# Rebuilding the stage between attention and experts, and filling TensorE's waits there with products of ones

## The diff under test

All engines now run one block: attention, middle, experts, with no common end between the first two. The SBUF layout is made anew: all eight `s_w1` are loaded during attention, `s_w2` loads begin when attention's last sums are done, and an expert pair's third chunks (64 rows each) share one 128-row chunk, so that the slot layer's first product takes 80 instead of 96 matmuls. Before the first unit, only the first pair of `m_w1` is multiplied, for expert 0 and directly in stacked form (`first_a`). All 64 units of expert 0 are written out; the four pairs' `a` (`pair_a`), the gate's maximum and the Sinkhorn steps stand between them. The results of expert 0's first six blocks are copied unweighted to `acc`, and GpSimd multiplies them by the gate after the last Sinkhorn step. `keep_busy` puts products of ones into free PSUM banks at ten places. `middle_pool` also splits expert 1's `w2`.

The core of the diff, with changes of indentation left out:

```diff
+    def keep_busy(pe, n, dst, blocks=4):
+        for _ in range(n):
+            pe.matmul(dst[:, 0:blocks * P], ones[:, :], ones[:, :].unsqueeze(1).to_broadcast([P, blocks, P]), start=True, stop=True)
...
             turn_x(NG - 2)
+            keep_busy(pe, 4, bank[0], 2)
             turn_x(NG - 1)
+            keep_busy(pe, 1, bank[0], 2)
             logits(NC - 1)
+            keep_busy(pe, 1, bank[0], 2)
             turn_logits(NC - 1)
...
+    def row_base(i):
+        return 5 + 6 * i
+    SUM_STEP = {row_base(i) + 3: i for i in range(SINKHORN)}
+    SUM_READ = {row_base(i) + 5: i for i in range(SINKHORN)}
+    RAW_BLOCKS = 6
...
+    def middle_sp(sp):
...
+        sp.wait_ge(sem("sums_ready"), NG)
+        for e in range(3):
+            second_layer(e)
+        sp.wait_ge(sem("y_ready"), NG)
+        for e in range(3, 6):
+            second_layer(e)
         sp.wait_ge(sem("slots_in_ready"), 1)
-            second_layer(1)
-            second_layer(2)
-            for e in range(3, NE):
-                sp.wait_ge(sem("first_done"), e - 1)
+        for e in range(6, NE):
             second_layer(e)
+        sp.wait_ge(sem("first_done"), 1)
         sp.dma_start(raw[0][:, :, :], m_w2[0]).then_inc(sem("raw_in0"), 16)
-            for e in range(2):
-                sp.wait_ge(sem("first_done"), RING + e)
-                main_w1(sp, e, m_slot[e])
-            for e in range(2, 5):
-                sp.wait_ge(sem("second_done"), e)
-                main_w1(sp, e, m_slot[e])
...
+        sp.wait_ge(sem("first_done"), 3)
+        main_w1(0)
+        for pair in range(1, NE // 2):
+            sp.wait_ge(sem("second_done"), 2 * pair)
+            main_w1(pair)
+        sp.dma_start(raw[1][:, :, :], m_w2[1]).then_inc(sem("raw_in1"), 16)
         sp.wait_ge(sem("a_ready"), 1)
+        load_a(sp, 1, 0)
...
     def middle_pe(pe):
+        keep_busy(pe, 3, bank[0], 2)
+        pe.wait_ge(sem("lmax_steps"), NC + 2)
         pe.transpose(bank[0][0:NSLOT, 0:P], lmax[:, :], ident[:, :]).then_inc(sem("lmax_turned"), 1)
+        keep_busy(pe, 2, bank[4], 2)
         pe.wait_ge(sem("diag_ready"), 1)
         pe.matmul(bank[1][:, 0:NSLOT], ones[0:NSLOT, :], diag[:, :], start=True, stop=True).then_inc(sem("lmax_spread"), 1)
+        keep_busy(pe, 3, bank[4], 2)
...
+        keep_busy(pe, 2, bank[4], 2)
         pe.wait_ge(sem("si_ready"), 1)
...
+        keep_busy(pe, 2, bank[4], 2)
         pe.wait_ge(sem("si_band_ready"), 1)
+        for pair in range(NE // 2):
+            for c in range(5):
+                e = 2 * pair + c // 2
+                band = si_band[:, c % 2, BAND * e:BAND * e + NSLOT] if c < 4 else si_band3[:, BAND * pair:BAND * pair + NSLOT]
                 for i in range(4):
...
+        def first_a(half):
+            for c in range(NK):
+                last = pe.matmul(bank[3 + half][:, :], soT[:, c, :, :].rearrange("k r s -> k (r s)"),
+                                 m_w1_t[0][:, (0, 1, 4)[c], half * HALF:(half + 1) * HALF], start=c == 0, stop=c == NK - 1)
+            last.then_inc(sem("a0_done"), 1)
...
+        def pair_a(pair):
+            pe.wait_ge(sem(f"m_w1_in{pair}"), 64)
+            for c in range(NK):
                 for i in range(4):
+                    par, half = i // 2, i % 2
+                    last = pe.matmul(a_bank(pair)[NSLOT * i:NSLOT * (i + 1), :], soT[:, c if c < 2 else 2 + par, 0, :],
+                                     m_w1_t[pair][:, 2 * par + c if c < 2 else 4, half * HALF:(half + 1) * HALF],
                                      start=c == 0, stop=c == NK - 1)
...
+        for n in range(N_UP):
+            tb, j = n // FJ, n % FJ
+            if n in SUM_STEP:
+                i = SUM_STEP[n]
+                pe.wait_ge(sem("lo_done"), n + 1)
                 pe.wait_ge(sem("cols_part"), i + 1)
+                pe.matmul(col_sums(i), ones[:, :], pcol_part[:, :], start=True, stop=True).then_inc(sem("cols_summed"), 1)
+            if n + 2 < N_UP:
+                up(pe, 0, 0, (n + 2) // FJ, (n + 2) % FJ)
...
+            down(pe, 0, 0, tb, tb % 2, j)
...
+            if j == 4 and tb < NE // 2:
+                if tb >= 1:
+                    pe.wait_ge(sem("acc_done"), TPB * tb)
+                pair_a(tb)
...
     def middle_dve(dve):
...
+        for n in range(N_UP):
+            tb, j = n // FJ, n % FJ
+            if n in SUM_READ:
+                dve.wait_ge(sem("hi_done"), n + 1)
+                col_read(SUM_READ[n])
+            low_hidden(dve, n, j)
...
             for i in range(SINKHORN):
+                if n == row_base(i):
+                    row_sums(i)
+                if n == row_base(i) + 1:
+                    row_scale(i)
+                if n == row_base(i) + 2:
+                    col_part(i)
+                if n == row_base(i) + 5:
+                    col_scale(i)
+            if 2 <= j < 2 + TPB and tb >= 1:
...
+                collect_first(tb - 1, j - 2)
+            if j == 6 and tb < NE // 2:
+                low_a(tb)
+        dve.wait_ge(sem("acc_zero"), 1)
+        dve.wait_ge(sem("acc_scaled"), RAW_BLOCKS)
```

More of the change, by code:

```diff
@@ new lines, in attention_sp, with load_o, load_group @@
+    def attention_sp(sp):
+        load_gate(sp, 0, 0, T)
+        def load_o(phase):
+            lo, hi = PHASES[phase]
+            sp.dma_start(x[:, :, :].rearrange("p (b c) d -> p b (c d)", c=NC)[:, :, lo * DM:hi * DM],
+                         o_nat[:, :, lo:hi, :].rearrange("b p c d -> p b (c d)")).then_inc(sem(f"o_in{phase}"), 16)
+        def load_group(i):
+            slot, g = i % SLOTS, tile_of(i)
+            for par in range(2):
+                src = qk_t[g, par, :, :].rearrange("d (x n) -> d x n", x=3)[:, 0:3 - par:2 - par, :]
+                sp.dma_start(qk[slot][LOW * par:LOW * par + D, :, :, :].rearrange("d x n t -> d x (n t)"), src)\
+                  .then_inc(sem(f"qk_in{slot}"), 16)
+            sp.dma_start(nt[slot][:, :], nat[g, :, :]).then_inc(sem(f"nat_in{slot}"), 16)
+        sp.wait_ge(sem("pads_zero"), 1)
+        load_group(0)
+        load_gate(sp, 0, T, S)
+        load_o(0)
+        sp.wait_ge(sem("pads_zero"), SLOTS)
+        for i in range(1, SLOTS):
+            load_group(i)
+        n = DM // P
+        for dst, src in ((phis, phi), (wgs, w_gate)):
+            sp.dma_start(dst[:, 0:n, :], src[0:n * P, :].rearrange("(c p) s -> p c s", p=P)).then_inc(sem("gate_weights_in"), 16)
+            sp.dma_start(dst[0:DM - n * P, n, :], src[n * P:DM, :]).then_inc(sem("gate_weights_in"), 16)
+        load_o(1)
+        for i in range(NG):
+            if i + SLOTS < NG:
+                sp.wait_ge(sem("sums_ready"), i + 1)
+                if i < NCS:
+                    sp.wait_ge(sem("share_ready"), i + 1)
+                load_group(i + SLOTS)
+            if i == 3:
+                load_o(2)
+            e, k = i // NK, i % NK
+            k0, ks = KCH[k]
+            if e == NE // 2 and k == 0:
+                sp.wait_ge(sem("rows_split"), 6)
+                sp.wait_ge(sem("cols_turned"), 2)
+            dst = s_w1_t[e // 2][:, 2 * (e % 2) + k, :] if k < 2 else s_w1_t[e // 2][LOW * (e % 2):LOW * (e % 2) + ks, 4, :]
+            sp.dma_start(dst, s_w1[e, k0:k0 + ks, :]).then_inc(sem("s_w1_early"), 16)
@@ new lines, in attention_pool, with mask, weigh_values, fade_state @@
+    def attention_pool(pool):
+        pool.memset(ones[:, :], 1.0).then_inc(sem("ones_ready"), 1)
+        pool.memset(ident[:, :], 0.0).then_inc(sem("ident_zero"), 1)
+        pool.wait_ge(sem("ident_zero"), 1)
+        pool.affine_select(out=ident[:, :], in_=ident[:, :], compare_op=ALU.not_equal, fill=1.0, base=0,
+                           pattern=[[-1, P]], channel_multiplier=1).then_inc(sem("ident_ready"), 1)
+        pool.memset(qk[0][:, 0, :, :], 0.0).then_inc(sem("pads_zero"), 1)
+        pool.memset(gmask[:, :], 1.0).then_inc(sem("mask_ones"), 1)
+        pool.wait_ge(sem("mask_ones"), 1)
+        pool.memset(gmask[:, :].rearrange("p (c t) -> p c t", t=T)[:, :, 0:1], 0.0).then_inc(sem("mask_ready"), 1)
+        for i in range(1, SLOTS):
+            pool.memset(qk[i][:, 0, :, :], 0.0).then_inc(sem("pads_zero"), 1)
+        for b in range(B):
+            pool.memset(state[b][:, :, :, :], 0.0).then_inc(sem("state_zero"), 1)
+        def mask(i):
+            for a in range(2):
+                pool.wait_ge(sem("exp_ready"), 2 * i + a + 1)
+                pool.affine_select(out=decay[i % 2][:, a, :, :], in_=decay[i % 2][:, a, :, :], compare_op=ALU.is_ge,
+                                   fill=0.0, base=0, pattern=[[0, PAIRS], [1, T]], channel_multiplier=-1)\
+                    .then_inc(sem("decay_ready"), 1)
+        def weigh_values(i):
+            if i >= NCS:
+                return
+            pool.wait_ge(sem("decay_ready"), 2 * i + 2)
+            pool.wait_ge(sem(f"nat_in{i % SLOTS}"), nat_landed(i))
+            if i >= 2:
+                pool.wait_ge(sem("share_ready"), i - 1)
```

(295 more changed lines are left out.)

1274 lines of the change are left out of this document (535 added, 739 removed).

## What the kernel has to compute

```python
def _moe_ref(x, phi, w1, w2):            # x: attention's output, 3072 x 320
    logits = x @ phi                     # 32 slots, 4 for each of 8 experts
    d = softmax of logits over tokens;  c = softmax of logits over slots
    slot_input = (d.T @ x).reshape(8, 4, 320)
    for e in range(8):
        h = np.maximum(slot_input[e] @ w1[e], 0.0)      # w1[e]: 320 x 1024
        slot_out[e] = h @ w2[e]                         # w2[e]: 1024 x 320
    return c @ slot_out                                 # 3072 x 320

def _moe2_ref(x, w_gate, w1, w2):        # x: the output of _moe_ref
    logits = x @ w_gate
    P = np.exp(logits - logits.max())
    for _ in range(8):                   # Sinkhorn
        P /= P.sum(1, keepdims=True) + 1e-09
        P /= P.sum(0, keepdims=True) + 1e-09
        P *= N / E
    for e in range(8):
        out += P[:, e:e + 1] * (np.maximum(x @ w1[e], 0.0) @ w2[e])
    return out
```

## Baseline

| | |
|---|---|
| median of 3 runs | 1020.42 us (1018.6 to 1036.8) |
| profiled execution: its own time, its span | 1020.29 us, 1018.6 us |
| TensorE busy, mean granted clock | 983.0 us (97%), 0.971 |
| VectorE, ScalarE, GpSimd busy | 524.6, 315.5, 168.0 us |
| DMA moved | 72.42 MB, mean 71 GB/s |

### One profiled run, no edit

How to read it: one execution, slowest core, us unless ns; L and a number is a source line. 1 busy time by engine, 2 the same in 40 slices (tenths; PEclk the granted TensorE clock), 3 DMA queues, 4 the chain that set the end, 5 groups by cost and what they waited for, 6 DMA issues and landing times.

```text
span 1018.6 us, 19281 instructions
## 1 busy us (share of the span) xinstructions
PE 983.0 (97%) x7229; PEld 912.0 (90%) x7229; DVE 524.6 (52%) x1113; ACT 315.5 (31%) x643; POOL 168.0 (16%) x154
## 2 busy tenths in 40 slices
PE   6999997978999999999999999999999999999998
PEld 3688884335899999999999999999999999999998
DVE  4877775235544445554444455444444554444454
ACT  2434321011333333333333333333333333333332
POOL 3387652032300110030003000300110030000000
PEclk7999997877999999999999999999999999999999
DMA  6587663897100200020002001000200020000111
GB/s 196 162 276 208 194 189 101 355 296 213 61 0 0 73 1 0 1 73 1 0 6 66 0 0 46 26 0 0 72 0 0 0 72 0 0 0 20 39 39 58
DMA packets 24042, 72.42 MB, mean 71 GB/s; under 512 B 3712, under 2 KB 7552, under 8 KB 21952
## 3 DMA queue, kind: packets, MB, share of 16 engines
q1 hardware_dynamic: 23712, 71.46, 22.5%
q10 hardware_dynamic: 288, 0.39, 0.1%
HBM read 63.72 MB, written 3.93 MB: 66 GB/s over the span
## 4 chain that ended last, share of the span: by engine, by line
PE 80%; DMA 2%; DVE 1%; issue 0%; ACT 0%; DVEq 0%; SPq 0%
PE bank L783 22%; PE bank L784 22%; PE bank L782 22%; PE bank L772 9%; DMA w_more<-in_m_w 2%; PE bank L1074 2%; PE bank L1120 1%; PE bank L1093 1%; PE bank L1041 1%; PE bank L1160 0%; DVE acc L890 0%; DVE pcol_part L1269 0%; PE bank L1058 0%; DVE prob L1280 0%; DVE psum_rows L1259 0%
## 5 line engine op out<-in xcount | busy, mean ns | idle before, releaser
L796 DVE SCALAR_TENSOR_TENSOR h_lo<-bank,h_hi 128x384 fp32r<-128x384 f32 x512 | 285.4, 558 | 383.2 <-ACT h_hi L791 383.2
L783 PE MATMUL bank<-w_lo,h_hi 128*128 128x320 f32 x1536 | 475.1, 309 | 0.0
L784 PE MATMUL bank<-w_hi,h_lo 128*128 128x320 f32 x1536 | 474.6, 309 | 0.0
L782 PE MATMUL bank<-w_hi,h_hi 128*128 128x320 f32 x1536 | 474.1, 309 | 0.0
L791 ACT ACTIVATE h_hi<-bank 128x384 fp32r<-128x384 f32 x512 | 251.3, 491 | 517.3 <-PE bank L772 517.3
L782 PEld LDWEIGHTS bank<-w_hi,h_hi 128*128 128x128 f32 x1536 | 289.4, 188 | 0.0
L784 PEld LDWEIGHTS bank<-w_hi,h_lo 128*128 128x128 f32 x1536 | 289.2, 188 | 0.0
L783 PEld LDWEIGHTS bank<-w_lo,h_hi 128*128 128x128 f32 x1536 | 288.2, 188 | 0.0
L772 PE MATMUL bank<-cT,a_buf 128*128 (+1 forms) x512 | 173.8, 340 | 0.4 <-DVE h_lo L796 0.4
L890 DVE SCALAR_TENSOR_TENSOR acc<-bank,prob,acc 128x320 f32 (+1 forms) x192 | 103.9, 542 | 3.0 <-PE bank L784 2.9
L868 POOL CAST w_hi<-raw 128x2560 fp32r<-128x2560 f32 x7 | 16.3, 2323 | 539.1 <-DMA raw<-in_m_w 451.1
(11 more groups left out here) (162 smaller groups left out, 463.5 us busy)
## 6 DMA issues: line engine op xcount, KB each, us to landing
s_w<-in_s_w SPq DMA_DIRECT2D x8, 1280.0 KB, 9.1
raw<-in_m_w SPq DMA_DIRECT2D x8, 1280.0 KB, 5.9
nat<-in_nat SPq DMA_DIRECT2D x24, 372.0 KB, 5.2
qk<-in_qk_t SPq DMA_DIRECT2D x48, 160.0 KB
w_ring<-in_s_w SPq DMA_DIRECT2D x14, 512.0 KB, 5.3
w_more<-in_m_w SPq DMA_DIRECT2D x5, 1024.0 KB, 19.9
out<-acc SPq DMA_DIRECT2D x8, 480.0 KB, 2.8
w_ring<-in_m_w SPq DMA_DIRECT2D x3, 1024.0 KB, 16.4
```

Of the source, the lines that this page charges most:

```text
L782: pe.matmul(dst, h_hi[j % HBUF][:, cols], w2_hi[par][:, j, :], start=j == 0, stop=False)
L783: pe.matmul(dst, h_hi[j % HBUF][:, cols], w2_lo[par][:, j, :], start=False, stop=False)
L784: last = pe.matmul(dst, h_lo[j % HBUF][:, cols], w2_hi[par][:, j, :], start=False, stop=j == FJ - 1)
L796: dve.scalar_tensor_tensor(h_lo[j % HBUF][:, :], bank[6 + j % 2][:, 0:TB], 0.0, h_hi[j % HBUF][:, :].bitcast(F32), ALU.max, ALU.subtract). ...
```

## A guess before measuring

TensorE, fully busy in 512 expert units, bounds the kernel from about 251 us; the virtual start moves to 235, 16 us earlier: 1020.4 - 16 = 1004 us. Range: 8 in 10 between 996 and 1013 us.

## Timing with the edit

The edit saved 1.5% of the run time.

The changed kernel takes 1004.03 us (median of 4, 1002.62 to 1005.76) against 1019.75 us of the kernel before: a ratio of 0.985, 95% interval 0.9827 to 0.9874, 15.7 us. The profiled execution, the quickest of the four (1002.62 us), has a span of 1000.9 us and a mean granted TensorE clock of 0.991.

The account below looks back on a forecast made before the run.

Parts of the forecast that it names:

- Where the gain can lie: Before about 251 us: from there 512 expert units at 1.49 us, 763 us, keep TensorE fully busy at full clock.
- The loads as the last wait: Before the experts: 11.8 MB at 344 GB/s to about 197 us, then 2.6 MB at 264 GB/s to about 207.
- From the pair to the first unit: After the first pair's loads: 6 us of wide products, some 4 us of rounding and gate logits; unit 0 near 217.
- The six wide products: Behind the first pair's loads, before unit 0: each about four times 0.25 us, so 6 us.
- The price in the first expert: Inside expert 0: 12 us narrow products, about 3 us column sums, about 3 us stalls and slow clock.
- the narrow products of `a`: Inside the first expert: 48 products at 0.25 us, 12 us.
- the column sums: Inside the first expert: eight of them, about 3 us.
- stalls and clock: Inside the first expert: short stalls with a slow clock at the start, about 3 us.
- The way to slower: Expert 0's 64 units: VectorE, with Sinkhorn steps between them, falls behind 0.6 us each, 38 us, giving 1042 us.
- The products of ones: They stand in waits and cost or give a few microseconds.

## Afterwards

### Why the prediction was right, and which terms were off

The forecast was 1004 us, 16 us earlier than before, and 1004.03 us was measured. **The main cause of the outcome is that the weights which the first unit waits for land 24.5 us earlier: at 205.1 us, while the kernel before waited for such weights until 229.6.** About 2 of the 24.5 us are lost between this landing and the first unit, and 5 to work that now stands between the first expert's units. That this landing sets the time was shown by moving it alone. With the slot layer's second weights loaded only from near 170 us on instead of from 162, the pair landed 6.0 us later and the kernel took 1010.0 us. With all four pairs of weights wanted first, the units began 31.9 us later and the kernel took 1034.4 us.

How the 24.5 us divide is shown only in part. In the kernel before, the first pair landed at 219.7 us and the second, which its first unit also wanted, at 229.6: wanting one pair saves these 9.9 us by the trace, and no run tried it alone (wanting all four is more than the kernel before did). The first pair itself lands 14.6 us earlier. Of this the run with the later loads shows 6.0. The rest was not tried: in the kernel before one more first-layer load of 1.31 MB stood ahead, and the DMA engines were held back from 178 to 188 us (share 0.75 and 0.72, now 1.01).

- *Where the gain can lie.* The forecast put all of it before the steady units, since 672 products in 100 us bound the rest. The steady stretch is unchanged at 672, and the end moved by 17.7 us in the profiles: the units begin 22.7 us earlier, less the 5 us.
- *The loads as the last wait.* The forecast called them eight loads, all wanted before expert 0. Eight is right for the two loads of each of four experts, so for two pairs of weights and not all four; the sum doesn't use it. Said to end near 207 us, the loads ended at 205.1, but by two errors of opposite sign. The forecast took 344 GB/s, a mean over a window in which the loads had been held back, for the slot layer's second weights and the raw load (expert 0's second weights) behind them. These ran at 422 GB/s, and the raw load landed at 194.1 us, not 197. The pair then took 11.0 us, not 10: its 2.6 MB came at 239 GB/s and not at 264.
- *From the pair to the first unit.* Forecast 10 us, measured 11.8 (205.20 to 217.01). The six wide products took 7.1 us, not 6: the first three took 4.51 us and the others 2.58, with a granted clock of 0.66 from 206 to 210 us, after the 4.0 us of waiting, and 1.00 from 210 to 215.
- *The price in the first expert.* Forecast 18 us: 12 for the narrow products of `a`, 3 for the column sums, 3 for stalls and clock. Measured 14.7: 11.1, 2.3, and little over 1 for the rest; in the kernel before 9.6 us of such work stood between the units. The stalls were oversized.
- *The way to slower,* VectorE falling behind with the Sinkhorn steps between the units, did not come: TensorE waited for its remainders 0.6 us over the whole first expert, and 2.2 us in a second execution.
- *The products of ones.* Said to cost or give a few microseconds, they give nothing that can be measured: 1003.69 us with them and 1003.44 without, on one chip. They do hold the clock, which without them fell to 0.64 from 163 to 175 us, and the slot inputs then take 5.2 instead of 3.4 us. The slot layer ends 1.6 us later without them, 3.9 in a second execution. But its end is not what holds the start: TensorE waits for the pair either way, 4 us with the ones and 1.6 without.

The mechanism was right. That the time came out so closely is luck: executions of one kernel differ by 3 us and more, and the sum closed because a load rate taken too low and stalls taken too long were largely offset by the pair's load and six wide products taken too short.

### What to carry to other kernels

Follow the last wait before the steady part back to its bytes, and count only those that must land before the first unit: here one pair was enough where two had been wanted, and the other loads went behind it. Load rates are best read from a stretch in which the queue was never held back, not from a mean, and for the loads of the same shape. Keeping TensorE's clock up pays only where TensorE itself ends last; before a DMA wait it lengthens the wait.

### What was not expected of the hardware

**The main experts' first weights came at 60% of the rate of the loads before them, and the size of the packets doesn't explain it.** The views of the DMA traffic of the changed kernel, from 165 to 193 us, from 195 to 230 us, and from 192.3 to 194 us:

```profile
DMA packets 1350, 11.80 MB, mean 422 GB/s; under 512 B 141, under 2 KB 141, under 8 KB 237
```

```profile
DMA packets 2317, 8.65 MB, mean 247 GB/s; under 512 B 211, under 2 KB 211, under 8 KB 2315
```

```profile
DMA packets 160, 0.68 MB, mean 401 GB/s; under 512 B 5, under 2 KB 5, under 8 KB 152
```

The DMA engines are full in all three. The first stretch moves mostly weights that lie as 10 KB per partition, the second rows of 1024 floats (4 KB). But the third has nearly only packets of 4 KB as well, and they ran at 401 GB/s: there the first of these loads was under way, 256 rows on 128 partitions. Each expert has two loads, such a one of 1 MB and one of the last 64 rows, 256 KB, on 64 partitions. The load ahead of them, expert 0's second weights, landed at 194.1 us and the first pair's four loads at 197.0, 199.8, 202.1 and 205.1: the small ones took 2.9 and 3.0 us, as long as or longer than the large ones with four times the bytes (2.9 and 2.2). So the loads on 64 partitions are the likelier cause. That is not shown: no run left them out or joined two of them into one.

**A Sinkhorn product on VectorE waited for GpSimd's subtraction to end.** The product of `prob` with the column factors, both in SBUF, takes 0.36 us. The one that met GpSimd's subtraction `w_lo` for expert 1 took 3.01 us in the changed kernel:

```profile
246.30 3.01 DVE L1206 TENSOR_TENSOR prob<-prob,psum_cols 128x192 f32<-128x192 f32 x1
...
256.32 0.36 DVE L1206 TENSOR_TENSOR prob<-prob,psum_cols 128x192 f32<-128x192 f32 x1
```

```profile
243.35 5.74 POOL L868 TENSOR_TENSOR w_lo<-raw,w_hi 128x2560 fp32r<-128x2560 f32 x1
```

It ended at 249.31, 0.2 us behind the subtraction (249.09). It took 4.65 us in a second execution of the same kernel, 0.76 and 3.95 us in two without the products of ones, 2.21 us with the later loads, 2.12 us with all four pairs wanted first, and 5.50 us with the first pair loaded ahead of expert 0's second weights. Each time it ended 0.2 us behind the subtraction: the earlier in the subtraction it began, the longer it took. The Trainium skill, page "SBUF — State Buffer", section "Who interferes with whom", says that a VectorE instruction with two SBUF inputs contends with a GpSimd instruction that reads SBUF, that the ports they share are an exclusive lock, and that the order of issue decides which of the two is blocked. This case's traces agree, with 0.36 us grown to as much as 5.50.
